# Attention and expert layers joined into one block, with the expert loop split and narrower routing in its second part

### What is the reference?

```python
for t in range(S):
    state = alpha[:, :, t, :, None] * state + np.einsum('bhd,bhe->bhde', k[:, :, t], v[:, :, t])
    y[:, :, t] = np.einsum('bhd,bhde->bhe', q[:, :, t], state)
...
logits = x @ w_gate
flat = logits.flatten()
order = np.argsort(-flat)
for idx in order:
    tok, e = (int(idx) // E, int(idx) % E)
    if assigned[tok] >= 0 or counts[e] >= cap:
        continue
    assigned[tok] = e
    counts[e] += 1
for e in range(E):
    mask = assigned == e
    out[mask] = np.maximum(x[mask] @ w1[e], 0.0) @ w2[e]
...
g = x @ w_gate; silu = g * (1.0 / (1.0 + np.exp(-g)))
return (silu * (x @ w_val) @ w_out)
```

### What was edited?

The attention's five programs are no longer a block of their own; each engine runs them directly ahead of its program for the layers, in the one block that is left. The attention's semaphores live to the end of the kernel. GpSimd gets a wait, ahead of the first (trial) gather, for VectorE's fourth comparison of the first count. The loops of VectorE and TensorE over passes 0 to 6 are written as two loops, passes 0 to 2 and 3 to 6; the first routes phases 1 to 3 over ten slots, the second phases 4 to 7 over six. The loops of the other engines stay.

```diff
@@ attention
-def attention(nc, qka, v, turn_gate, ident, causal, x_rows, stored, logits, w, quick, consts):
+def attention(nc, sems, qka, v, turn_gate, ident, causal, x_rows, stored, logits, w, quick, consts):
...
-            return ctx.enter_context(nc.semaphore(name))
+            return sems.enter_context(nc.semaphore(name))
...
-        quick.use(ps_state)
-
-        block = ctx.enter_context(nc.Block())
...
-        @block.vector
-        def _(dve):
+        def vector(dve):
+            quick.use(ps_state)
...
-        @block.tensor
-        def _(pe):
+        def tensor(pe):
+            quick.use(ps_state)
...
+        return Programs(sync, gpsimd, scalar, vector, tensor)
@@ routing
 SLOTS = 10
+LATE_SLOTS = 6
...
+LOOPS = ((0, 3, SLOTS), (3, E - 1, LATE_SLOTS))
@@ vector_step
-        by_slot = [P, SLOTS, TILES]
+        slots = self.slots
+        by_slot = [P, slots, TILES]
+        held, held_part = self.held[:, 0:slots], self.held_part[:, 0:slots]
...
-            self.compare(dve, self.slot_best, slice(0, SLOTS), self.fine_cuts[:, n, :])
+            self.compare(dve, self.slot_best[:, 0:slots], slice(0, slots), self.fine_cuts[:, n, :])
@@ tensor_step
-            for j in range(SLOTS):
+            for j in range(self.slots):
                 mm = pe.matmul(self.ps_count, self.at_row[:, j, :], self.slot_choice[:, j, :],
-                               start=(j == 0), stop=(j == SLOTS - 1))
+                               start=(j == 0), stop=(j == self.slots - 1))
@@ layers, gather_first (GpSimd)
+                pool.wait_ge(quick.over_cut_ready, 4)
                 for r in range(2):
                     pool.wait_ge(stored[r], 16 * UNITS // 2)
@@ layers, vector (and the same in tensor)
-            with dve.Fori(0, E - 1) as e:
-                expert(e)
+            for start, end, quick.slots in LOOPS:
+                with dve.Fori(start, end) as e:
+                    expert(e)
             expert(E - 1, last=True)
@@ build, for each of the five engines
             @block.vector
             def _(dve):
+                attended.vector(dve)
                 first.vector(dve)
```

More of the change, by code:

```diff
@@ L127, in part, with sync @@
             return qka_in[u % BUFFERS][:, n * PAIRS * P:(n + 1) * PAIRS * P].rearrange("p (a t) -> p a t", a=PAIRS)
-        @block.sync
-        def _(sp):
+        def sync(sp):
             def load(u):
@@ L298, in _, with gpsimd @@
             quick.end_first_round_vector(dve)
-        @block.gpsimd
-        def _(pool):
+        def gpsimd(pool):
             def scale_q(u):
@@ L315, in _, with scalar @@
                     quick.set_up_tables(pool)
-        @block.scalar
-        def _(act):
+        def scalar(act):
             def k_copy(i, j):
@@ L1108, in vector_step @@
             link(dve.tensor_tensor(self.place_of, self.place, self.free, ALU.mult))
-            link(dve.tensor_tensor(self.held, self.place_of.unsqueeze(1).broadcast_to(by_slot),
-                                   self.numbers[:, 1:SLOTS + 1].unsqueeze(2).broadcast_to(by_slot), ALU.is_equal))
+            link(dve.tensor_tensor(held, self.place_of.unsqueeze(1).broadcast_to(by_slot),
+                                   self.numbers[:, 1:slots + 1].unsqueeze(2).broadcast_to(by_slot), ALU.is_equal))
             link(dve.tensor_tensor(self.numbered, self.choice[:],
@@ L1116, in vector_step @@
             for of, into in ((o.best, self.slot_best), (self.number, self.slot_number)):
[L1117 to L1120, removed]
+                link(dve.tensor_tensor(held_part, held, of.unsqueeze(1).broadcast_to(by_slot), ALU.mult))
+                link(dve.tensor_reduce(into[:, 0:slots], held_part, AX_X, ALU.add))
+            se = [P, slots, E]
+            link(dve.tensor_tensor(self.slot_choice[:, 0:slots, :], self.slot_number[:, 0:slots].unsqueeze(2).broadcast_to(se),
                                    self.numbers[:, 1:E + 1].unsqueeze(1).broadcast_to(se), ALU.is_equal))
@@ L1721, in layers @@
         idt_bits = idt[:, :].bitcast(BF16)
-        quick.use(ps_x)
         last_turned = (ps_acc[T3 - 1], ps_up[1][0], ps_up[1][1])
@@ L1929, in vector @@
         def vector(dve):
+            quick.use(ps_x)
             def x_part(n, k, bank):
@@ L2139, in tensor @@
                         tr.then_inc(first_turned, 1)
-            with pe.Fori(0, E - 1) as e:
-                expert(e)
+            for start, end, quick.slots in LOOPS:
+                with pe.Fori(start, end) as e:
+                    expert(e)
             expert(E - 1, last=True)
@@ L2158, in build @@
             w.gated_raw = early.enter_context(nc.sbuf_tensor("gated_raw", [P, GC, 3 * DM], F32))
-            attention(nc, qka, v, turn_gate, ident, causal,
+            attended = attention(nc, ctx, qka, v, turn_gate, ident, causal,
                       x_rows.rearrange("(b c p) n -> b c p n", b=B, p=P), stored, logits, w, quick, consts)
@@ L2171, in _ @@
             def _(sp):
+                attended.sync(sp)
                 first.sync(sp)
@@ L2180, in _ @@
             def _(pool):
+                attended.gpsimd(pool)
                 first.gpsimd(pool)
@@ L2189, in _ @@
             def _(act):
+                attended.scalar(act)
                 first.scalar(act)
@@ L2206, in _ @@
             def _(pe):
+                attended.tensor(pe)
                 first.tensor(pe)
```

### Where does the old version spend its time?

How to read it: one execution, slowest core, us unless ns; L and a number is a source line. 1 busy time by engine, 2 the same in 40 slices (tenths; PEclk the granted TensorE clock), 3 DMA queues, 4 the chain that set the end, 5 groups by cost and what they waited for, 6 DMA issues and landing times.

```text
span 834.2 us, 16416 instructions
## 1 busy us (share of the span) xinstructions
PE 808.0 (97%) x5991; PEld 775.1 (93%) x5991; DVE 504.2 (60%) x1135; ACT 299.8 (36%) x607; POOL 240.3 (29%) x275
## 2 busy tenths in 40 slices
PE   8999994899999999999999999999999999999996
PEld 5888883799999999999999999999999999999996
DVE  8999997757464655475546554655565556542332
ACT  2566652432343234323432343233323332333221
POOL 3322211598622042204130413040405040504001
PEclk9999996899999999999999999999999999999999
DMA  8988853402200230023002300230023002300000
GB/s 299 307 312 290 288 175 113 137 1 88 92 29 0 84 96 28 0 75 104 28 0 75 104 19 9 75 104 19 9 75 104 19 9 75 95 19 20 1 1 32
DMA packets 25922, 71.18 MB, mean 85 GB/s; under 512 B 3825, under 2 KB 10481, under 8 KB 25889
## 3 DMA queue, kind: packets, MB, share of 16 engines
q1 hardware_dynamic: 19296, 56.41, 20.7%
q0 software_dynamic: 3136, 9.64, 3.6%
q10 hardware_dynamic: 3456, 4.72, 1.5%
HBM read 61.32 MB, written 9.44 MB: 85 GB/s over the span
## 4 chain that ended last, share of the span: by engine, by line
PE 81%; DMA 1%; issue 1%; DVE 0%; POOL 0%; SPq 0%; ACT 0%; POOLq 0%; DVEq 0%; ACTq 0%
PE ps_up L2019 49%; PE ps_acc L2019 30%; DMA w_raw<-in_experts 1%; PE ps_turn_again L1218 1%; PE ps_turn L2025 1%; DMA x_tok<-x_rows,slot_token 0%; PE ps_turn_again L1002 0%; PE ps_up L2025 0%; PE ps_turn_again L1244 0%; DVE quick_at_row L915 0%; SPq L1752 0%; POOL out L1812 0%; ACT w_high L1879 0%; POOLq L604 0%; POOL quick_first_part L982 0%
## 5 line engine op out<-in xcount | busy, mean ns | idle before, releaser
L2019 PE MATMUL ps_up<-z_high,gated_high 128*128 128x384 f32 x576 | 195.6, 340 | 0.0
L2019 PE MATMUL ps_up<-z_low,gated_high 128*128 128x384 f32 x576 | 192.6, 334 | 0.0
L2019 PE MATMUL ps_up<-z_high,gated_low 128*128 128x384 f32 x576 | 192.5, 334 | 0.0
L1789 POOL TENSOR_TENSOR w_low<-w_raw,w_high 128x384 fp32r<-128x384 f32 x124 | 122.6, 1015 | 242.6 <-ACT w_high L1879 239.7
L1963 DVE TENSOR_TENSOR act_out<-ps_up,act_out 128x384 f32<-128x384 f32 x96 | 53.4, 557 | 91.5 <-ACT act_out L1895 90.7
L2019 PEld LDWEIGHTS ps_up<-z_high,gated_high 128*128 128x128 f32 x576 | 108.4, 188 | 0.0
L2019 PEld LDWEIGHTS ps_up<-z_low,gated_high 128*128 128x128 f32 x576 | 108.1, 188 | 0.2
L2019 PEld LDWEIGHTS ps_up<-z_high,gated_low 128*128 128x128 f32 x576 | 108.2, 188 | 0.0
L1898 ACT CAST u_high<-ps_up 128x384 fp32r<-128x384 f32 x95 | 45.8, 482 | 164.9 <-DVE ps_up L1967 164.9
L1895 ACT ACTIVATE act_out<-ps_up 128x384 f32<-128x384 f32 x96 | 47.3, 492 | 137.1 <-PE ps_up L2019 137.0
L2019 PE MATMUL ps_acc<-gated_high,u_high 128*128 128x384 f32 x285 | 95.9, 336 | 0.0
(11 more groups left out here) (261 smaller groups left out, 1409.0 us busy)
## 6 DMA issues: line engine op xcount, KB each, us to landing
w_raw<-in_experts SPq DMA_DIRECT2D x64, 384.0 KB, 3.1
qka_in<-in_qka SPq DMA_DIRECT2D x22, 770.5 KB, 5.8
gated_raw<-in_gated SPq DMA_DIRECT2D x12, 576.0 KB, 6.0
v_in<-in_v SPq DMA_DIRECT2D x24, 192.0 KB, 5.4
x_rows<-y_rows ACTq DMA_DIRECT2D x24, 192.0 KB, 3.9
qka_in<-in_qka SPq DMA_DIRECT2D x2, 512.0 KB, 4.9
qka_in<-in_qka SPq DMA_DIRECT2D x2, 258.5 KB, 4.0
out<-o_tok,to_rows POOLq DMA_INDIRECT x24, 2.6
```

Of the source, the lines that this page charges most:

```text
L1789: part = pool.tensor_tensor(w.low[:, m % RING, cols], w.raw[:, m % RING, cols], w.high[:, m % RING, cols].bitcast(F32), ALU.subtract)
L2019: mm = pe.matmul(acc, lhs[a], rhs[b], start=(first and i == 0), stop=(last and i == 2))
```

### How long did it take before?

| what | value |
|---|---|
| measured, median | 837.18 us |
| the profiled execution's own time | 835.98 us |
| its span in the profile | 834.2 us |
| TensorE matmul busy | 808.0 us (97%) |
| VectorE busy | 504.2 us (60%) |
| ScalarE busy | 299.8 us (36%) |
| GpSimd busy | 240.3 us (29%) |
| mean granted TensorE clock | 0.986 |
| share of TensorE in the chain that ended last | 81% |

### What was expected?

TensorE was taken to bound the kernel, except VectorE's serial phase 0 routing between attention and first pass. Block end 0.5 + slots 1.2 = 1.7 us, perhaps a little more: 837.18 - 1.9 = 835.3 us, range 834.1 to 836.5.

### Faster or slower?

The edit hardly moved the run time (-0.27%).

| | before | after |
|---|---|---|
| measured, median | 836.89 us (9 runs) | 834.90 us (9 runs) |
| ratio, 95% interval | | 0.9973 (0.9964 to 0.9981) |
| the profiled execution's own time | 835.98 us | 834.94 us |
| its span | 834.2 us | 833.1 us |
| TensorE matmul busy, instructions | 808.0 us, 5991 | 806.4 us, 5943 |

The kernel is 2.0 us faster by the medians; by the interval, the gain lies between 1.6 and 3.0 us. The spans of the two profiled executions differ by 1.1 us alone. The profiled execution of before was a lucky one, 0.9 us under its kernel's median and 0.7 us under the lowest of the 51 measured executions of this kernel (836.70 us), while that of after is at its median. This matters for everything that is read from the two traces.

The account below looks back on a forecast made before the run.

Parts of the forecast that it names:

- the slots: Second loop's counting rounds on TensorE: six small matmuls for ten, 48 fewer at 25 ns, 1.2 us gained, all on the path.
- the block's end: VectorE's serial routing of phase 0, between attention and first pass: removing the block end gains about 0.5 us.
- about 0.2 without a row behind it: Rest of the block's entry and exit: perhaps a little more gain, taking the sum of 1.7 us to 1.9 us.
- VectorE has slack: Second loop: VectorE's comparisons get shorter too, but with its slack that is worth nothing.
- The split of the loop: TensorE and VectorE passes: a loop entry replaces a jump back; matmuls 0.17 to 0.18 us apart there, so taken as free.
- The danger named: Second loop body: TensorE or VectorE stands some 4 us for new code, giving about 839.5 us; chance of slower 0.07.
- GpSimd's new wait: Wait ahead of the trial gather: ends about when the block ended before, so off the path.
- the meeting of the engines: At the attention block's end: holds VectorE from 132.02 to 132.56 us, against 0.03 us one round later; about 0.5 us goes.
- ScalarE's wait of 3.3 us: At the attention block's end: counted as nothing, since ScalarE's splits of weights are ready before the rows are.

### Why was the prediction right, and where it was not?

The main cause of the measured 2.0 us (836.89 to 834.90, ratio 0.9973) is two gains of about the same size: TensorE does 48 small matmuls less in the expert passes, and the end of the attention's block, with a stop behind it, is gone from the serial routing of VectorE and TensorE. With the narrower slots alone, the blocks still apart, the kernel took 835.73 us against 837.03 us. With the joined block alone it took 835.84 us. The forecast was 835.3 us, and the measured time is 0.4 us below it, within the range of 834.1 to 836.5 us. In part that is luck: the forecast took off 1.9 us, 1.2 for the slots, 0.5 for the block's end and about 0.2 without a row behind it, while the two halves alone gained 2.5 us together and the whole only 2.0 us.

**The slots: right, and to size.** The prediction took ten matmuls at 0.25 us and called four fewer, in three rounds of four phases, 48 x 25 ns = 1.2 us, all on the path because TensorE never waits there. The six matmuls that are left in a round take 0.15 us in the chain. From the first product to the end the profiles of ten-slot kernels take 679.7 to 680.0 us and those of six-slot kernels 678.6 and 678.8 us. VectorE's busy time fell by 6.6 us (504.2 to 497.6), and that bought nothing beside these 1.2 us, as the prediction said, since VectorE has slack in the passes.

**The split of the loop: right.** It was taken to be free. With ten slots throughout and the block joined, two loops took 835.75 us and one loop 835.84 us; where the second loop begins the matmuls are 0.17 to 0.18 us apart as elsewhere. The danger named, a stop of some 4 us at new loop code, did not come, and no run shows a stop of that length. The profile's queues show the new code arriving beside the work: on the instruction queue q8 four packets of 16 KB, 0.07 MB, bring code between 407 and 500 us, while the first pass of the new loop runs, and the matmuls go on beside them. The prediction took GpSimd's new wait to be off the path, and it is: the trial gather begins at 133.45 us in the changed kernel and at 133.44 us in the kernel before, and in the joined kernel with one loop at 134.18 us without a loss of time.

**The block's end: right in kind, too small by half.** This is the term of the sum that was mis-sized. The prediction priced it at the idle 0.54 us of VectorE in the profile of before. It is worth 1.2 to 1.3 us by the medians. There is a second stop in two of the three profiles of two-block kernels, in the first counting round after the block's end: VectorE waits 1.34 to 1.36 us for TensorE's count instead of 0.55 us. TensorE's 24 matmuls of that count run on time; its signal comes 0.8 us late. The execution that the prediction was read from did not have it, and was 0.9 us faster than its kernel's median. A second profile of the same kernel had it, with 3.60 us between the first two rises of the base (VectorE's updates of the level it counts from) instead of 2.80 us, and so had the kernel with blocks apart and fewer slots, profiled at its median (3.61 us). The four joined kernels show 2.29 to 2.54 us. From 3.6 us to these is 1.1 to 1.3 us, which is the measured gain of joining. In the two executions with the stop TensorE's granted clock also stayed at 0.50 longer (to 155.0 and 155.4 us, against 153.0 us or earlier in the others), and the stretch from the second rise to the first product is 0.2 to 0.3 us longer. That the stop is the usual thing is inferred, from the three profiles and from 51 measured executions of before of which none is under 836.70 us. The sign was there before the prediction: a profiled execution of 835.98 us beside a lowest measured run of 837.02 us.

**Read across the two profiles, the mistake would have been the other way.** There the first product moved from 154.22 to 154.28 us, as if joining had brought nothing. The profile of after had started a third of a microsecond later (the first rise at 132.14 instead of 131.80 us), and that of before lacked the usual stop.

**The meeting itself is cheap.** The prediction called the 0.54 us the meeting of the engines. With such a meeting put back into the joined kernel, it took 836.04 us against 835.84 us without, and VectorE's pause was 0.14 us. So the cost of this block's end lies for the most part in something else that comes with leaving one block's code and entering the next; that is reached by taking the one from the other, and no run isolates it. The prediction counted nothing for ScalarE's wait of 3.3 us at the block's end. Put back as 2.83 us, it came with no more than 0.2 to 0.3 us.

**What stays open.** Why TensorE's signal of the first count after the old block end comes 0.8 us late in some executions and not in others isn't shown. An instruction packet of 0.02 MB moves on q8 at 133.5 to 134.2 us in the two-block kernels and at 129 to 131.5 us in the joined ones without a meeting, which looks like a cause; but the lucky execution of before and the joined kernel with the meeting have it in the late place too and lack the stop. The Trainium skill ("Runtime: NRT & Kernel Launch", section "Instruction fetch mechanics") says that a taken branch to code outside the two pages held forces a fetch by DMA before the engine goes on. The late packet and the stop at the change of blocks would fit that. TensorE's loop does not: across its jump back the matmuls stay 0.17 to 0.18 us apart, and on q8, the queue that also brings the packets in the first pass of the new loop, the kernel before moves five packets of 16 KB between 156 and 240 us, in pass 0, and none from 240 to 750 us. So there the code of a whole pass is at hand again without a fetch, if q8 is TensorE's queue, which its timing suggests and no view states.

By the medians the two gains add up to 2.5 to 2.6 us and the change brought 2.0 us. In the profiles the stretch from the first rise of the base to the end is 2.2 us shorter, 701.0 us in the changed kernel against 703.2 us in the second profile of before. Ahead of it the executions differ in when the attention ends: the first rise stands at 132.14 us in the changed kernel and anywhere from 131.76 to 132.29 us in the others, and 0.5 us apart in the two profiles of one kernel. The remainder of half a microsecond is no larger than that scatter, and it was not followed up.

### What carries over to other kernels?

Compare the profiled execution's own time with the median before pricing anything from its rows. When the effect looked for is a few tenths of a microsecond and the profiled run lies 0.9 us off, take a second profile first. On a serial stretch between two stages, the end of a block can cost more than the idle time in front of the next block's first instruction: here 1.2 us, of which a bare meeting explains 0.2 to 0.3 us. On an engine that never waits, small matmuls add up by their spacing in the chain (25 ns each here); fewer of them, alone, gained the full 1.2 us. When two changes are made at once, a total near the forecast does not show that its terms were right: run the halves apart.

### What did the runs show of the hardware that was not expected?

- A drain and a meeting of all five engines cost VectorE 0.14 us from one instruction to the next, 0.1 us more than with no meeting (0.03 to 0.04 us). The end of a block cost it 0.54 us in each of three profiles, and 0.8 us more in the following count in two of them.
- In those two profiles the delay lies between TensorE's last matmul of the count and its signal: 0.97 and 0.99 us from the matmul's start to the signal, 0.18 us in the profile without the stop.
- The first count after the join is 0.2 us longer than later ones in the changed kernel and in the joined one with two loops: 0.76 and 0.77 us of VectorE's idle time instead of 0.55 us. With one loop it is not, and with the meeting it is 0.68 us.
- The granted TensorE clock fell to 0.50, the lower of the two levels (1.2 GHz), between 130.9 and 131.7 us in six of the seven profiles and at 132.5 us in the joined kernel with one loop; before that TensorE had been doing small matmuls between waits. The kernel with the later fall was not the faster one (835.84 us against 835.75 us with two loops). The clock came back to 1.00 at 151.3 to 153.0 us in the five profiles without the stop and at 155.0 and 155.4 us in the two with it, each time while TensorE was busy nearly without a break with wide products and the turning of rows.
- On TensorE's path, a second loop body of the same kind cost nothing: 0.07 MB of instruction packets on q8 in its first pass, and matmuls 0.17 to 0.18 us apart where the loop begins.
- Single executions of 898.86, 1608.97 and 2427.13 us turned up among runs that otherwise agree within 3 us, also for the unchanged kernel.
